# Fused attention, gated convolution and mixture of experts: transposes in two 64-row halves, and three loads or stores issued later

### Which function is being tuned?

```python
def phi(x):                                   # linear attention features
    proj = einsum('bhsd,df->bhsf', x, w_phi)  # 64 -> 128
    proj = proj - max(abs(proj), axis=-1)
    return concat([exp(proj), exp(-proj)], axis=-1)
q_p, k_p = phi(q), phi(k)
kv, z = einsum('bhsf,bhsd->bhfd', k_p, v), k_p.sum(axis=2)
x = (q_p @ kv) / (q_p . z + 1e-6)             # -> (B, S, H * D)

gate = sigmoid(causal_depthwise_conv(x, conv_w))   # 5 taps over s
x = (gate * (x @ w_val)) @ w_out

logits, local = x @ w_gate, sigmoid(x @ w_local)
e[s] = argmax(logits[s]) if s == 0 or local[s] < 0.5 else e[s - 1]
out[s] = softmax(logits[s])[e[s]] * (relu(x[s] @ w1[e[s]]) @ w2[e[s]])
```

### What was edited?

The two transpose banks become one tensor of two banks. A slab is transposed as two halves of 64 rows, each half's result in its own bank, so a slab has 64 columns in each of them; all eight q slabs are one group (before: two groups of four), and x and both mixed slabs are the second (before: one for x, one for the mixed ones). A step thus has two counts of `turned` and `turn_read` in place of four. In `turn_q` and `turn_x` the waits are followed by an increment of a semaphore that nobody waits for. ScalarE reads the banks with patterns that put the halves together, and takes x ahead of the mixed slab's exponentials. The load of w_val is issued with pair 7, w_out, the first four weight chunks and the blank rows behind the last pair's loads.

```diff
--- before.py
+++ after.py
@@ -59,9 +59,10 @@
     SLABS = G + 1
     KVW = D + 1
     VW = MIX * KVW + 2 * KVW
-    TURNS = 4
+    TURNS = 2
     PROJ = 3
     HALO = TAPS - 1
+    QMIX = (FULL + 1) * HALF
     LG = 3
     LGW = 32
     SEG = S + HALO
@@ -214,7 +215,8 @@
 
     ctx = ExitStack()
     with ctx:
-        turn_ps = [ctx.enter_context(nc.psum_tensor(f"turn{i}", [P, 512], F32)) for i in range(2)]
+        turn2 = ctx.enter_context(nc.psum_tensor("turn2", [P, 2, 512], F32))
+        turn_ps = [turn2[:, i, :] for i in range(2)]
         pair_ps = ctx.enter_context(nc.psum_tensor("pair_ps", [P, 2, 512], F32))
         mix_ps = ctx.enter_context(nc.psum_tensor("mix_ps", [P, 512], F32))
         num_ps = ctx.enter_context(nc.psum_tensor("num_ps", [P, 2, 512], F32))
@@ -244,6 +246,7 @@
         num_ok = sem("num_ok")
         den_ok = sem("den_ok")
         normed = sem("normed")
+        let_on = sem("let_on")
         conv_step = sem("conv_step")
         woutt_in = sem("woutt_in")
         wog_made = sem("wog_made")
@@ -304,13 +307,13 @@
 
         def x_turned(n):
 
-            return TURNS * n + 7 if n + 1 < PAIRS else ALL_TURNS
+            return TURNS * n + 4 if n + 1 < PAIRS else ALL_TURNS
 
         CONSTS = 23
         LOOPS = 2
         PADT = 3
         PADS = -(-(SLOTT + FEWT) // PADT)
-        assert 4 + PADS <= PAIRS
+        LATE_WVAL = 7
 
         lg_pieces = [(kv_ps, slice(0, 512)), (num_ps[:, 0, :], slice(512, LGS))]
         lgt_ps = [num_ps[:, 1, :], proj_ps[0]]
@@ -426,8 +429,6 @@
             load_v(Step(0, 1), 1, False)
             sp.dma_start(wout_t[:], w_out_t.rearrange("(c p) n -> p c n", p=P)).then_inc(woutt_in, 16)
             sp.dma_start(conv_sb[:], conv_w).then_inc(convw_in, 16)
-            sp.dma_start(wval_sb[:], w_val.rearrange("(c p) n -> p c n", p=P)).then_inc(wval_in, 16)
-            sp.wait_ge(consts_made, 7)
 
             def place_free(i):
 
@@ -473,13 +474,18 @@
             for n in range(2, PAIRS):
                 load_kq(Step(0, n), n % 2, True)
                 load_v(Step(0, n), n % 2, True)
-                if n == 3:
-                    sp.wait_ge(wog_made, 1)
-                    sp.dma_start(wout_sb[:], w_out.rearrange("(c p) n -> p c n", p=P)).then_inc(wout_in, 16)
-                if 0 <= n - 4 < PADS:
-                    at = slice((n - 4) * PADT, min((n - 3) * PADT, SLOTT + FEWT))
-                    sp.dma_start(slots[:, at, :],
-                                 padrow[:].unsqueeze(1).to_broadcast([P, at.stop - at.start, ROW])).then_inc(pad_out, 16)
+                if n == LATE_WVAL:
+                    sp.dma_start(wval_sb[:], w_val.rearrange("(c p) n -> p c n", p=P)).then_inc(wval_in, 16)
+            sp.wait_ge(wog_made, 1)
+            sp.dma_start(wout_sb[:], w_out.rearrange("(c p) n -> p c n", p=P)).then_inc(wout_in, 16)
+            for i in range(STAGES):
+                load_chunk(i)
+            sp.wait_ge(consts_made, 7)
+            for i in range(PADS):
+                at = slice(i * PADT, min((i + 1) * PADT, SLOTT + FEWT))
+                sp.dma_start(slots[:, at, :],
+                             padrow[:].unsqueeze(1).to_broadcast([P, at.stop - at.start, ROW])).then_inc(pad_out, 16)
+
             def load_first_rows():
 
                 sp.wait_ge(g_hi, TT)
@@ -495,7 +501,7 @@
                 sp.wait_ge(yt_copy, 1)
                 sp.dma_start(ysl[:], sorted_rows[P:2 * P, :]).then_inc(slot_in, 16)
 
-            for i in range(2 * CPU * E):
+            for i in range(STAGES, 2 * CPU * E):
                 if i == 2 * CPU:
                     load_first_rows()
                 if i == 2 * CPU + STAGES:
@@ -619,43 +625,38 @@
 
         @block.tensor
         def _(pe):
-            def number_of(n, j):
-
-                return n.times(TURNS, j - 1) if n.k or not isinstance(n.loop, int) else min(j, 2)
-
-            def bank_free(number):
-
-                if not (isinstance(number, int) and number < 2):
-                    pe.wait_ge(turn_read, number - 1)
-
-            def turn_q(n, j):
-
-                bank = turn_ps[j]
+            def banks_free(n, group):
+
+                if not (isinstance(n.loop, int) and n.k == 0 and group == 0):
+                    pe.wait_ge(turn_read, n.times(TURNS, group))
+
+            def turn_halves(src, at):
+
+                for h in range(2):
+                    rows = slice(h * HALF, (h + 1) * HALF)
+                    ins = nc.tensor.transpose(turn2[:, h, at:at + HALF], src[rows], ident[rows, rows])
+                return ins
+
+            def turn_q(n):
+
                 pe.wait_ge(shifted_ok, n.times(PROJ, 3))
-                bank_free(number_of(n, j))
-                for s in range(FULL):
-                    ins = nc.tensor.transpose(bank[:, s * P:(s + 1) * P], shifted[:, SLABS + 1 + j * FULL + s, :], ident[:])
+                banks_free(n, 0)
+                pe.sem_inc(let_on, 1)
+                for s in range(MIX):
+                    ins = turn_halves(shifted[:, SLABS + 1 + s, :], s * HALF)
                 ins.then_inc(turned, 1)
 
-            def turn_x(n, number, bank):
+            def turn_x(n):
 
                 pe.wait_ge(normed, n.times(1, 1))
-                bank_free(number)
-                for s in range(FULL):
-                    ins = nc.tensor.transpose(bank[:, s * P:(s + 1) * P], xo[:, s * P:(s + 1) * P], ident[:])
-                ins.then_inc(turned, 1)
-
-            def turn_x_mixed(bank):
-                return nc.tensor.transpose(bank[:, P:2 * P], xo[:, FULL * P:(FULL + 1) * P], ident[:])
-
-            def turn_mixed(n, first):
-
-                bank = turn_ps[1]
-                pe.wait_ge(turn_read, 2) if first else bank_free(number_of(n, 3))
-                ins = nc.tensor.transpose(bank[:, 0:P], shifted[:, SLABS + mixed_at(n), :], ident[:])
-                if not first:
-                    ins = turn_x_mixed(bank)
-                ins.then_inc(turned, 1)
+                pe.sem_inc(let_on, 1)
+                for s in range(FULL + 1):
+                    ins = turn_halves(xo[:, s * P:(s + 1) * P], s * HALF)
+                return ins
+
+            def turn_mixed(n):
+
+                return turn_halves(shifted[:, SLABS + mixed_at(n), :], QMIX)
 
             def product(dst, x, w, first, last):
 
@@ -715,12 +716,12 @@
 
             def numerators(n, first):
                 pe.wait_ge(kvz_ok, n.times(1, 1))
-                pe.wait_ge(turn_read, number_of(n, 1) + 1)
+                pe.wait_ge(turn_read, n.times(TURNS, 1))
                 if not first:
                     pe.wait_ge(normed, n.times(1))
                 for g in range(G):
                     if g == MIX:
-                        pe.wait_ge(turn_read, number_of(n, 3) + 1)
+                        pe.wait_ge(turn_read, n.times(TURNS, 2))
                     bank, at = (0, FULL) if g == MIX else (g // FULL, g % FULL)
                     for f in range(2):
                         for a in range(2):
@@ -735,17 +736,17 @@
                 first = isinstance(n.loop, int) and n.k == 0
                 if left >= 1:
                     project_k(n + 1)
-                for j in range(2):
-                    turn_q(n, j)
+                turn_q(n)
                 for f in range(2):
                     sum_kv(n, f)
                 if first:
                     make_wog()
                 if left >= 1:
                     project_q(n + 1)
+                banks_free(n, 1)
                 if not first:
-                    turn_x(n + (-1), number_of(n, 2), turn_ps[0])
-                turn_mixed(n, first)
+                    turn_x(n + (-1))
+                turn_mixed(n).then_inc(turned, 1)
                 if left >= 2:
                     project_mixed(n + 2)
                 if first:
@@ -807,9 +808,8 @@
                 for i in range(2 * CT):
                     val(b, i)
                     if b == 0 and i == 1:
-                        turn_x(Step(0, PAIRS - 1), ALL_TURNS - 2, turn_ps[0])
-                        bank_free(ALL_TURNS - 1)
-                        turn_x_mixed(turn_ps[1]).then_inc(turned, 1)
+                        banks_free(Step(0, PAIRS), 0)
+                        turn_x(Step(0, PAIRS - 1)).then_inc(turned, 1)
             pe.wait_ge(gated_ok, B * 2 * CT)
 
 
@@ -1003,14 +1003,17 @@
 
         @block.scalar
         def _(act):
-            def number_of(n, j):
-                return n.times(TURNS, j - 1) if n.k or not isinstance(n.loop, int) else min(j, 2)
-
-            def exp_q(n, j):
-                at, w = (j * FULL, FULL) if j < 2 else (MIX, 1)
+            def exp_q(n):
+                for h in range(2):
+                    for f, sign in ((0, 1.0), (1, -1.0)):
+                        ins = nc.scalar.activation(q_phi[:, f, 0:MIX, h * HALF:(h + 1) * HALF],
+                                                   turn2[:, h, :].rearrange("p (s x) -> p s x", x=HALF), ACT.Exp, scale=sign)
+                return ins
+
```

(33 more changed lines are left out.)

### Where does the old version spend its time?

How to read it: one execution, slowest core, us unless ns; L and a number is a source line. 1 busy time by engine, 2 the same in 40 slices (tenths; PEclk the granted TensorE clock), 3 DMA queues, 4 the chain that set the end, 5 groups by cost and what they waited for, 6 DMA issues and landing times. The chain is left out here.

```text
span 524.9 us, 13345 instructions
## 1 busy us (share of the span) xinstructions
PE 509.0 (97%) x5386; PEld 432.3 (82%) x5386; DVE 300.2 (57%) x492; ACT 262.0 (50%) x450; POOL 220.7 (42%) x224
## 2 busy tenths in 40 slices
PE   7999999999999999999999999999999999999993
PEld 6898999999999999678887777888887778888872
DVE  4686878889976554287507568222374669322231
ACT  2565676676785331563626576222555668322330
POOL 3079999999999960436620001000110011100001
PEclk9999999999999999999999999999999999999997
DMA  8466474664510000006679498211382977111101
GB/s 283 152 212 204 136 228 160 201 195 143 176 57 1 1 1 0 1 1 197 245 261 302 154 343 325 83 40 40 98 302 46 353 271 280 41 40 45 54 21 44
DMA packets 31351, 75.34 MB, mean 144 GB/s; under 512 B 4159, under 2 KB 4415, under 8 KB 31296
## 3 DMA queue, kind: packets, MB, share of 16 engines
q1 hardware_dynamic: 25600, 60.37, 34.2%
q0 software_dynamic: 3104, 9.46, 4.7%
q10 hardware_dynamic: 2592, 4.74, 3.0%
HBM read 57.46 MB, written 17.55 MB: 143 GB/s over the span
## 5 line engine op out<-in xcount | busy, mean ns | idle before, releaser
L568 POOL TENSOR_TENSOR gate<-gate,tap 128x576 f32<-128x576 f32 x64 | 93.5, 1460 | 5.3
L612 POOL DMA_INDIRECT out_rows<-o_sb,meta_cur x18 | 19.1, 1064 | 145.4 <-DVE o_sb L1455 145.4
L1440 DVE TENSOR_TENSOR h_t<-pair_ps,h_t 128x512 fp32r<-128x512 f32 x36 | 24.9, 691 | 93.5 <-ACT h_t L1178 93.5
L662 PE MATMUL num_ps<-wts,y_t 128*128 128x512 f32 x144 | 59.5, 413 | 1.4 <-PEq L999 1.4
L662 PE MATMUL turn<-wts,h_t 128*128 128x512 f32 x144 | 60.0, 417 | 0.0
L1171 ACT ACTIVATE h_sb<-num_ps 128x512 f32<-128x512 f32 x36 | 21.6, 600 | 71.9 <-PE num_ps L664 71.9
L663 PE MATMUL turn<-wts,h_t 128*128 128x512 f32 x144 | 57.0, 396 | 0.0
L663 PE MATMUL num_ps<-wts,y_t 128*128 128x512 f32 x144 | 56.9, 395 | 0.0
L664 PE MATMUL num_ps<-wts,y_t 128*128 128x512 f32 x144 | 56.9, 395 | 0.0
L664 PE MATMUL turn<-wts,h_t 128*128 128x512 f32 x144 | 56.9, 395 | 0.0
L1214 DVE TENSOR_REDUCE absmax<-pair_ps 128x8 f32<-128x1024 f32 x31 | 38.0, 1224 | 28.5 <-PE pair_ps L671 28.4
(11 more groups left out here) (212 smaller groups left out, 1117.5 us busy)
## 6 DMA issues: line engine op xcount, KB each, us to landing
ring<-in_w SPq DMA_DIRECT2D x36, 512.0 KB, 6.4
stage<-in_w SPq DMA_DIRECT2D x28, 512.0 KB, 6.3
kq_t<-in_kq SPq DMA_DIRECT2D x15, 576.0 KB, 6.3
sorted_rows<-padrow SPq DMA_DIRECT2D x9, 771.0 KB, 5.5
v_sb<-in_v_aug SPq DMA_DIRECT2D x16, 325.0 KB, 3.2
ysl<-sorted_rows ACTq DMA_DIRECT2D x18, 257.0 KB, 2.7
wout_t<-in_w_out_t SPq DMA_DIRECT2D x1, 1024.0 KB, 8.7
wval_sb<-in_w_val SPq DMA_DIRECT2D x1, 1024.0 KB, 10.0
```

Of the source, the lines that this page charges most:

```text
L568: nc.gpsimd.tensor_tensor(g, g, tap[:, t % 2, :], ALU.add).then_inc(conv_step, 1)
L662: nc.tensor.matmul(dst, x[0], w[0], start=first, stop=False)
L1440: V.tensor_tensor(parts[1], proj_ps[half][:], parts[0].bitcast(F32), ALU.subtract).then_inc(ht_ok, 1)
```

### What were the times without the change?

| profiled execution | value |
|---|---|
| its own time | 526.65 us |
| span | 524.9 us |
| TensorE busy (PE) | 509.0 us, 97% |
| VectorE busy (DVE) | 300.2 us, 57% |
| ScalarE busy (ACT) | 262.0 us, 50% |
| GpSimd busy (POOL) | 220.7 us, 42% |
| granted TensorE clock | 0.994 |

### What did the forecast say?

TensorE was taken to limit the pair stage: 0.3 us saved on each of 15 steps, 4.5 us, cut to 2.7 by GpSimd's convolution, loads zero; 527.5 - 2.7 = 524.8 us, between 522.6 and 528.6.

### Did it help?

The edit cost 1.2% of the run time.

The changed kernel takes 534.02 us (median of 4 runs, 532.94 to 534.67) beside 527.5 us: ratio 1.0122, 95% interval 1.0102 to 1.0143. It is 6.5 us slower; the forecast was 524.8 us.

What follows compares the result with a forecast made beforehand.

Steps and rivals of the forecast that it cites:

- its first: Pair stage: TensorE is the limit, never idling over several steps; a cheaper transpose saves 0.3 us a step, 4.5 us over 15.
- The saving of the halves: TensorE's q and x turns: 100 ns a slab from 129, 14 slabs, less 0.1 us for increments: 0.3 us a step.
- The upper bound: Slab's two half transposes: at most 145 ns, from two projection matmul pairs side by side with 128 columns.
- VectorE eats some of it: Before the x turn: VectorE ends the x rows at 110.84, 0.3 us before that turn can start behind the projection.
- The losing way that I named: Half transposes: weight loads do not overlap, 145 ns a slab, 532.3 us at worst; slower had chance 0.18.
- Its milder case: Half transposes' weight loads not overlapping, with only half of the loss showing: 529.5 us.
- The later loads and blank rows: Moved loads and stores: no TensorE instruction waits for this traffic, so zero effect.
- The convolution as a cap: Behind the pair stage: GpSimd's nearly gapless convolution, slower per pair than TensorE's step, cuts the saving to 2.7 us.
- The slack of two half-tiles: Last batch: TensorE can run two half-tiles ahead of its first multiply, about 1.8 us plus 1 us of slack.

Runs made afterwards that it cites:

- the unrolled kernel: Against the changed kernel: steps 1 to 8 of the pair loop written out on TensorE, ScalarE and VectorE, no hardware loop; 521.86 us, ratio 0.9904.
- the quiet kernel: Against the changed kernel without hardware loop: w_out, first weight chunks and blank rows issued only once the last numerators are done; 522.91 us, ratio 0.9934.
- the loop kernel: Against the kernel before: only the order of loads and stores of the change, whole-slab transposes and hardware loop kept; 524.98 us, ratio 0.9954.
- the unrolled one: Against the kernel before: loads and stores of the change and no hardware loop, whole-slab transposes kept; 527.53 us, ratio 0.9995.

### Why was the prediction wrong?

The forecast was 524.8 us; the kernel took 534.0. Every term for the engines was near or too careful; what was missing is the supply of instructions.

**The main cause.** TensorE's hardware loop ran its second turn in the kernel before without fetching an instruction (no packet of the instruction queue from 60 to 96 us). The halves add 101 instructions to it, 1743 in place of 1642, and it then lies in eight blocks of 256 in place of seven and is fetched anew: 4.80 us of standstill at its end, a step at the lower clock behind it (the sums of kv 4.02 us in place of 2.53), and small gaps after. An instruction packet landed 1.58 us before the standstill ended. With 30 tiny matmuls put where TensorE waited anyway, so that the same loop starts 120 instructions later and lies in seven blocks, the changed kernel took 523.05 us in place of 534.02: the placement costs 11.0 us. The counter-test: the kernel before with the change's loads, its loop untouched but moved by 60 instructions into eight blocks, went from 524.98 to 542.02 us, of which 8.45 us are the 60 instructions themselves; it stalled 3.82 us at the same point. The added instructions by themselves are not the cause: with 60 in front, the changed kernel's loop is still in eight blocks and stalls 4.05 us, with 130 it is in seven and does not stall. The step of the forecast that failed is its first, that TensorE is limited in the pair stage by what it executes and that a cheaper transpose therefore shortens every step. The forecast had only durations of engines in it; that the program also had to arrive was in no term.

**The saving of the halves.** I had taken 100 ns a slab, between the 68 ns of two records over 65 columns and the 145 ns of two projection records, less 0.1 us a step for the increments: 0.3 us a step. The q turn measured 73 ns a slab (0.58 us for eight), from 129, and the step fell from 9.16 to 8.67 us, 0.49 us. The upper bound was the wrong kind of row: the projection's halves have 128 moving columns, these have 64 and came out near the lower bound. The increments cost nothing in the steps: without them, and without the loop, the kernel took 522.63 us against 521.86 with them.

**VectorE eats some of it.** This came true: TensorE waits 0.25 to 0.35 us in front of the x turn in most steps, since VectorE ends x at 104.93 and the turn starts at 105.03.

**The losing way that I named.** It was that the weight loads of two halves would not overlap. I had priced it at 145 ns a slab; 73 ns were measured, so it did not happen and the loss came from elsewhere. (Its milder case was added up wrong: half of 4.8 us on 527.5 is 529.9 us, not 529.5.)

**The later loads and blank rows were put at zero.** No data wait depended on them, which is right, but the instruction packets go through the same DMA engines, and in the unrolled kernel the first late one starts 4.1 us later under this traffic than without it (136.52 against 132.39). In the kernel before their move alone is worth 2.4 us (524.98 beside 527.35): a stall of 1.1 us in the pairs goes. With the halves it is worth much more: the changed kernel with the loads where they were took 541.53 us against 534.02, and 533.08 against 521.86 without the loop. In the last pairs it has a price: gaps of 2.19, 1.88 and 1.76 us under 356 GB/s. They are 256 instructions apart, and with the traffic held back the same gaps in the unrolled kernel are gone. There this did not shorten the whole (522.91 us against 521.86), since the convolution holds the end.

**The convolution as a cap.** I said that GpSimd's convolution would let through 2.7 us of the pair stage's gain. It is a cap: in the unrolled kernel with quiet last pairs TensorE waited 3.27 us for the last batch's gate, and with a tap cut there the span fell by 3.6 us. The start of the logits moved from 209.99 to 205.97 us in the unrolled kernel, so it lets 4.0 us through rather than 2.7, and to 205.20 us with the last pairs quiet, 4.8 us, where the wait for the gate shows that the cap is reached. The slack of two half-tiles was the right mechanism and too small a term (its 1.8 and 1 us make 2.8, not 2.7).

**The sum.** 527.35, less 2.4 for the moved loads, less 1.9 for the halves when the loop stays in seven blocks (524.98 to 523.05), plus 11.0 for the eighth block: 534.0 us. These are differences of four measured kernels, so they must add up and are no separate proof. The 1.9 us are small beside the 7.4 us that 15 shorter steps give, because three gaps at block edges in the last pairs take 5.2 us (1.20, 1.93 and 2.02) back: the projection with w_val starts at 153.86 us against 156.15. In the profiles of before and after the 8.0 us of span are 6.6 us up to the logits (209.99 to 216.61) and 1.4 behind them, of which 1.2 are waits at the start of an expert's branch (L999), 1.22 and 1.38 us in place of one of 1.43:

```profile
444.81 0.47 PE L663 MATMUL num_ps<-wts,y_t 128*128 128x512 f32 x1 [1.38 <-PEq L999]
```

Between the two placements of the changed loop the profiles differ by 12.6 us: 10.4 up to the logits (216.61 against 206.20) and 2.3 in these waits (2.6 against 0.3). They come and go with the program's layout. No run was made to test them, but all twelve of 0.9 us or more, in seven of the kernels, end 1.8 to 1.9 us after an instruction packet landed, so they too look like late instructions.

**What stays open.** Why seven blocks stay and eight do not: that the store holds eight and one is needed for what is fetched ahead would explain it, but is only argued. Nor is the number of blocks told apart from where in its block the loop ends: the two places of the changed loop without a stall end at 9.87 and 9.91, those with one at 9.40 and 9.63. Why traffic makes an instruction packet start late is open as well. The Trainium skill, page "Runtime: NRT & Kernel Launch", section "Instruction fetch mechanics", gives 2048 instructions for TensorE, eight such blocks, which fits; the same section also says that there is no instruction cache to profit from and that the cost of a block is mostly hidden, and here the trace differs from both: a turn of seven blocks fetches nothing, and three block edges under 356 GB/s of traffic cost 1.76 to 2.19 us each.

### What carries over to other kernels?

When a change adds instructions to an engine's hardware loop, or ahead of it, look at the packets of the instruction queue in the loop's second turn: none means that the loop stays, and a gap marked "issue" at the loop's end with packets behind it means that it doesn't; all placements tried here were of one kind or the other. Then the cheapest cures are to shift the loop by instructions that run in an idle stretch (534.0 to 523.1 us here) or to write it out (521.9 us), and both are to be tried before the change is judged.

Gaps inside a run of equal matmuls, where the program waits for nothing, were late instructions here: see whether a packet of the instruction queue lands a constant time before each gap ends (1.2 to 1.6 us here), count the instructions between two of them, and move bulk traffic away from that stretch.

A faster front stage is only worth what the slowest chain beside it lets through; here that is GpSimd's convolution, whose last sigmoid starts between 191.5 and 192.9 us while the end of TensorE's pair stage moves from 157.75 to 149.31 us.

### What did the runs show of the hardware that was not expected?

- A loop of 1642 instructions of TensorE that touches seven blocks of 256 ran its second turn with no instruction packet; moved by 60 instructions, it was fetched anew (7 packets from 72 to 106 us) and stalled 3.82 us at its end.
- A gap for want of instructions ends 1.2 to 1.6 us after the instruction packet has landed; at an expert's branch it is 1.8 to 1.9 us. A packet takes 0.9 to 2.0 us, half of them under 1.1 us.
- The stalls in straight code stand 255 to 257 instructions apart, at the same place modulo 256 in two kernels. Those of the last pairs need full DMA engines (356 GB/s from 140 to 164 us in the kernel after; 37 and 3 GB/s from 130 to 140 and 140 to 150 us in the quiet kernel, without gaps). Smaller ones, 0.59 to 0.82 us, come with 22 to 113 GB/s too (at 49.88, 76.56 and 119.14 us in the kernel after). With whole-slab transposes the same traffic left no such gap in the loop kernel's last pairs, and one of 0.69 us in the unrolled one's.
- 60 increments of a semaphore in a row at TensorE's start delayed its first matmul by 8.45 us and 130 by 19.13 us, 0.15 us for each of the 70 more; two of them in each step, in front of the transposes, cost nothing that could be measured.
- Two float32 transposes of 64 rows side by side, 64 moving columns each, take 73 ns a pair against 129 ns for one of 128 rows.
